# Averaged scores on 32-column tiles, local outputs on four 64 by 64 tiles, low parts of x ahead of weight pieces

**Trace summary.** How to read it: one execution, slowest core, us unless ns; L and a number is a source line. 1 busy time by engine, 2 the same in 40 slices (tenths; PEclk the granted TensorE clock), 3 DMA queues, 4 the chain that set the end, 5 groups by cost and what they waited for, 6 DMA issues and landing times.

```text
span 974.0 us, 20421 instructions
## 1 busy us (share of the span) xinstructions
PE 948.5 (97%) x7912; PEld 886.3 (91%) x7912; DVE 515.4 (53%) x1072; ACT 292.3 (30%) x759; POOL 139.0 (14%) x158
## 2 busy tenths in 40 slices
PE   5799999999999999999999999999999999999998
PEld 3789999899998999999999999999999999999997
DVE  8477555555655656565554544445445444444433
ACT  4556333332423333333334531111111111111111
POOL 5676010010000000010104840000000000000000
PEclk9999999999999999999999999999999999999999
DMA  9465221211211322212106530020010100100000
GB/s 256 146 183 174 74 70 49 85 52 49 95 48 42 95 67 75 61 59 72 47 7 198 164 100 1 1 65 1 0 65 0 65 0 0 65 0 0 32 0 32
DMA packets 31746, 63.16 MB, mean 65 GB/s; under 512 B 2992, under 2 KB 14256, under 8 KB 31664
## 3 DMA queue, kind: packets, MB, share of 16 engines
q1 hardware_dynamic: 31664, 62.02, 20.6%
HBM read 52.57 MB, written 9.44 MB: 64 GB/s over the span
## 4 chain that ended last, share of the span: by engine, by line
PE 91%; DVE 3%; POOL 2%; DMA 2%; issue 1%; ACT 1%; SPq 0%; ACTq 0%; DVEq 0%
PE ps L1025 51%; PE ps L1062 20%; PE ps L1045 14%; PE ps L976 2%; POOL w_lo L442 2%; PE ps L924 1%; DMA w_raw<-w 1%; PE ps L932 1%; PE ps L987 1%; PE ps L962 1%; DMA qk<-qk 1%; DVE h_lo L852 0%; DVE qk_d_early L699 0%; ACT w_hi L553 0%; ACT turned_early L532 0%
## 5 line engine op out<-in xcount | busy, mean ns | idle before, releaser
L1025 PE MATMUL ps<-x_hi,w_hi 128*128 128x288 f32 x768 | 232.9, 303 | 7.8 <-POOL x_lo L479 4.4
L1025 PE MATMUL ps<-x_lo,w_hi 128*128 128x288 f32 x768 | 227.2, 296 | 0.0
L1025 PE MATMUL ps<-x_hi,w_lo 128*128 128x288 f32 x768 | 226.4, 295 | 0.0
L604 ACT CAST h_hi<-hidden 128x288 fp32r<-128x288 f32 (+1 forms) x192 | 90.8, 473 | 383.7 <-DVE hidden L889 332.0
L852 DVE TENSOR_TENSOR h_lo<-hidden,h_hi 128x288 fp32r<-128x288 f32 (+1 forms) x192 | 113.1, 589 | 95.1 <-ACT h_hi L604 91.8
L1025 PEld LDWEIGHTS ps<-x_hi,w_hi 128*128 128x128 f32 x768 | 144.4, 188 | 12.2 <-issue 8.3
L1025 PEld LDWEIGHTS ps<-x_hi,w_lo 128*128 128x128 f32 x768 | 145.0, 189 | 0.0
L1025 PEld LDWEIGHTS ps<-x_lo,w_hi 128*128 128x128 f32 x768 | 144.8, 189 | 0.0
L887 DVE TENSOR_SCALAR gated<-ps,alpha_sb 128x384 f32<-128x384 f32 x96 | 59.3, 618 | 159.4 <-PE ps L1025 159.4
L1045 PE MATMUL ps<-h_hi,w_hi 128*128 128x288 f32 x384 | 115.5, 301 | 0.2
L1062 PE MATMUL ps<-w_lo,h_hi 128*128 128x512 f32 x288 | 113.2, 393 | 0.0
(11 more groups left out here) (128 smaller groups left out, 1435.5 us busy)
## 6 DMA issues: line engine op xcount, KB each, us to landing
w_raw<-w SPq DMA_DIRECT2D x68, 256.0 KB, 2.8
qk<-qk SPq DMA_DIRECT2D x30, 436.0 KB, 3.5
vsrc_one<-vsrc SPq DMA_DIRECT2D x29, 288.0 KB
vwin<-vwin SPq DMA_DIRECT2D x30, 192.0 KB, 2.4
y_t<-y_sb SPq DMA_DIRECT2D x8, 576.0 KB, 3.4
x_raw<-y_t SPq DMA_DIRECT2D x6, 768.0 KB, 5.7
out<-y_sb SPq DMA_DIRECT2D x5, 768.0 KB, 4.0
qk_early<-qk SPq DMA_DIRECT2D x2, 436.0 KB, 6.5
```

The costliest lines, as they stand in the source:

```text
L604: nc.scalar.copy(h_hi[r][:, 0:width], hidden[r][:, 0:width]).then_inc(h_hi_ready, 1)
L1025: mm = nc.tensor.matmul(out_ps, w[:, piece, 128 * k:128 * k + 128], x_parts[low][:, k, :], start=(k == 0 and n == 0), stop=(k == KC - 1 an ...
```

**Starting point.**

| what | value |
|---|---|
| time, median of 3 runs | 974.62 us (973.73 to 976.14) |
| profiled execution, its own time | 975.75 us |
| its span | 974.0 us |
| PE (TensorE matmul) busy | 948.5 us (97%) |
| PEld (TensorE weight load) busy | 886.3 us (91%) |
| DVE (VectorE) / ACT (ScalarE) / POOL (GpSimd) busy | 515.4 / 292.3 / 139.0 us |
| chain that ended last | PE 91%, DVE 3%, POOL 2%, DMA 2% |
| granted TensorE clock | 1.0 over the span |

**Computes.**

```python
q_d, k_d, v_d = (a.reshape(B, H, S // 4, 4, D).mean(axis=3) for a in (q, k, v))
out_d = sm_attn(q_d, k_d, v_d)                      # 144 averaged tokens
out_up = np.repeat(out_d, 4, axis=2)
mask = np.abs(pos[:, None] - pos[None, :]) < 4      # local band of 7 keys
out_local = softmax(where(mask, scale * q @ k.T, -1e9)) @ v
x = (out_up + out_local)                            # -> (2304, 512)
x = (silu(x @ w_gate) * (x @ w_val)) @ w_out        # 512 -> 1536 -> 512
h = x @ w_in                                        # 512 -> 2048
out = (maximum(h, 0) + alpha * minimum(h, 0)) @ w2_out
```

**Patch.** The averaged scores of a head, one matmul with 72 output partitions before, become three with 32, 32 and 8. The local outputs, six matmuls of 128 rows by 64 columns with 96 queries each, become twelve of 64 rows by 64 columns with 48 queries each; the block diagonal is two groups deep instead of four, the two row halves write to two PSUM banks, and the order of the queries, of the v windows and of the reads that add the parts up follows this. The wait for the copy of the transposed probabilities stands before the local outputs, since these now write to the bank that it reads. In mode 1 TensorE adds to a semaphore of its own ahead of the averaged scores and ahead of the local outputs; nobody waits for these two. At the start GpSimd does the low parts of x before weight pieces 2 to 5, and ScalarE does its piece 2 after the last two steps of pair 3. In two places not shown here the buffers `turned_alone` and `turned_one` take the same new shape as `turned_early`.

```diff
@@ -26,6 +26,10 @@
 TQ = TB // TILES
 GROUPS = 4
 GQ = TQ // GROUPS
+TILE_ROWS = 2
+ROW_GROUPS = GROUPS // TILE_ROWS
+HALF_Q = TB // TILE_ROWS
+ROW_Q = ROW_GROUPS * GQ
 SCORED = GQ
 GK = 32
 HQ = TB // FACTOR
@@ -40,7 +44,7 @@
 
 DOWN = TILES * GK
 STATS = 2 * TILES + 2
-DOWN_O = TB
+DOWN_O = HALF_Q
 
 
 TOKENS, DM = BATCH * SEQ, HEADS * HEAD
@@ -119,8 +123,12 @@
         def down_t_ps(mode, k):
             return bank(scores_ps[mode][k][1])[0:HQ, 0:2 * SEQ_D]
 
-        def att_ps(mode, k):
-            return bank(scores_ps[mode][k][0])
+        def att_ps(mode, k, r):
+            return bank(scores_ps[mode][k][r])
+
+        def att_both(mode, k):
+            n = scores_ps[mode][k][0]
+            return ps[:, n * BANK:(n + 2) * BANK].rearrange("p (r b) -> p r b", r=TILE_ROWS)[:, :, 0:HALF_Q].rearrange("p r (s f) -> p r s f", f=FACTOR)
 
         with ExitStack() as early:
             sb("first_pieces", [128, EARLY_HI, PIECE], where=early)
@@ -134,7 +142,7 @@
             x_f32_early = [sb(f"x_f32_early{k}", [128, TB], where=early) for k in range(1, PAIRS)]
             band_tmp = sb("band_tmp", [128, GROUPS, GK], BF16, where=early)
             flipped_early = [sb(f"flipped_early{k}", [128, 2 * TILES, GK], where=early) for k in range(1, PAIRS)]
-            turned_early = [sb(f"turned_early{k}", [128, 2 * TILES, GROUPS, GK], where=early) for k in range(2, PAIRS)]
+            turned_early = [sb(f"turned_early{k}", [128, 2 * TILES, ROW_GROUPS, GK], where=early) for k in range(2, PAIRS)]
             ident_bf = sb("ident_bf", [128, 128], BF16, where=early)
             first_max = sb("first_max", [128, PAIRS, STATS], where=early)
             first_neg = sb("first_neg", [HQ, PAIRS, 2], where=early)
@@ -232,6 +240,7 @@
         v_averaged_pool = sem("v_averaged_pool")
         x_lo_early = sem("x_lo_early")
         turned_zeroed = sem("turned_zeroed")
+        scores_begun = sem("scores_begun")
         scores_ready = sem("scores_ready")
         masked = sem("masked")
         local_max_found = sem("local_max_found")
@@ -249,6 +258,7 @@
         act_turned = sem("act_turned")
         down_turned = sem("down_turned")
         down_copied = sem("down_copied")
+        outputs_begun = sem("outputs_begun")
         att_ready = sem("att_ready")
         up_ready = sem("up_ready")
         x_added = sem("x_added")
@@ -484,10 +494,10 @@
             normalise(2, 2, 0)
             normalise(3, 3, 0)
             average_v(3)
-            split_rest(2)
             for k in range(PAIRS - 1):
                 split_x_lo(k)
-                split_rest(3 + k)
+            for j in range(POOL_PIECES, EARLY_PIECES):
+                split_rest(j)
             for k in range(PAIRS):
                 first, end = act_pieces(k), act_pieces(k + 1)
                 for j in range(first, min(first + 2, end)):
@@ -529,7 +539,7 @@
                     act.wait_ge(turned_zeroed, PAIRS)
                 for i in range(GROUPS):
                     rows = slice(GK * i, GK * i + GK)
-                    ins = nc.scalar.copy(turned[mode][k][rows, :, i, :], flipped[mode][k][rows, :, :])
+                    ins = nc.scalar.copy(turned[mode][k][rows, :, i % ROW_GROUPS, :], flipped[mode][k][rows, :, :])
                 ins.then_inc(act_turned, 1)
 
             def copy_down_t(a, k, mode):
@@ -566,14 +576,14 @@
             turn_local(0, 2, 0)
             split_x_hi(0, 0, 0, 0)
             copy_down_t(0, 2, 0)
-            first_weights_hi(2)
             turn_local(0, 3, 0)
             split_x_hi(1, 0, 1, 0)
             copy_down_t(0, 3, 0)
+            first_weights_hi(2)
+            split_x_hi(2, 0, 2, 0)
             first_weights_hi(3)
-            split_x_hi(2, 0, 2, 0)
+            split_x_hi(3, 0, 3, 0)
             first_weights_hi(4)
-            split_x_hi(3, 0, 3, 0)
             first_weights_hi(5)
             act.sem_inc(y02_copied, 4)
 
@@ -762,13 +772,14 @@
 
                 q = PAIRS * a + k
                 dve.wait_ge(att_ready, q + 1)
-                o = att_ps(mode, k)
                 if not mode and k:
                     dve.wait_ge(x_added, k)
-                nc.vector.tensor_scalar(up[:, :], o[:, DOWN_O:DOWN_O + HQ], 1.0 / FACTOR, None, ALU.mult).then_inc(up_ready, 1)
+                nc.vector.tensor_scalar(up[:, :], att_ps(mode, k, 0)[:, DOWN_O:DOWN_O + HQ], 1.0 / FACTOR, None, ALU.mult).then_inc(up_ready, 1)
                 dve.wait_ge(up_ready, q + 1)
-                nc.vector.tensor_tensor(x_f32[mode][k][:, :].rearrange("p (s f) -> p s f", f=FACTOR), o[:, 0:TB].rearrange("p (s f) -> p s f", f=FACTOR),
-                                        up[:, :].unsqueeze(2).to_broadcast([128, HQ, FACTOR]), ALU.add).then_inc(x_added, 1)
+                each = HALF_Q // FACTOR
+                nc.vector.tensor_tensor(x_f32[mode][k][:, :].rearrange("p (r s f) -> p r s f", r=TILE_ROWS, f=FACTOR), att_both(mode, k),
+                                        up[:, :].rearrange("p (r s) -> p r s", r=TILE_ROWS).unsqueeze(3).to_broadcast([128, TILE_ROWS, each, FACTOR]),
+                                        ALU.add).then_inc(x_added, 1)
 
             def split_x_lo(n, half, k, mode):
                 dve.wait_ge(x_hi_ready, n + 1)
@@ -917,7 +928,7 @@
             def local_scores(k, half, mode):
                 for t in range(TILES):
                     for i in range(GROUPS):
-                        first = TQ * t + GQ * i
+                        first = HALF_Q * (i // ROW_GROUPS) + ROW_Q * t + GQ * (i % ROW_GROUPS)
                         keys = TB + TB * half + first
                         for e in range(2):
                             rows = slice(HEAD * e, HEAD * e + HEAD)
@@ -927,10 +938,12 @@
                 return last
 
             def down_scores(k, mode):
-                for e in range(2):
-                    rows = slice(HEAD * e, HEAD * e + HEAD)
-                    last = nc.tensor.matmul(down_ps(mode, k, e), qk_d[mode][k][rows, 0:HQ], qk_d[mode][k][rows, KD0:AVERAGED],
-                                            start=True, stop=True)
+                for first in range(0, HQ, GK):
+                    end = min(first + GK, HQ)
+                    for e in range(2):
+                        rows = slice(HEAD * e, HEAD * e + HEAD)
+                        last = nc.tensor.matmul(down_ps(mode, k, e)[first:end, :], qk_d[mode][k][rows, first:end],
+                                                qk_d[mode][k][rows, KD0:AVERAGED], start=True, stop=True)
                 return last
 
             def pair_scores(a, k, half, mode):
@@ -947,6 +960,7 @@
                                          start=True, stop=True, skip_group_check=True)
                 if mode:
                     pe.wait_ge(qk_averaged, q + 1)
+                    pe.sem_inc(scores_begun, 1)
                     down_scores(k, mode)
                     local_scores(k, half, mode).then_inc(scores_ready, 1)
                 else:
@@ -969,13 +983,18 @@
                     pe.wait_ge(vwin_in[pr], 16 * (PAIRS // 2) * a + 16 * (k // 2))
                 else:
                     pe.wait_ge(vwin_in[k], 16)
-                o = att_ps(mode, k)
+                pe.wait_ge(down_copied, q + 1)
+                if mode:
+                    pe.sem_inc(outputs_begun, 1)
                 for t in range(TILES):
                     for e in range(2):
                         rows = slice(HEAD * e, HEAD * e + HEAD)
-                        nc.tensor.matmul(o[rows, t * TQ:(t + 1) * TQ].rearrange("p (i q) -> p i q", q=GQ), vwin_sb[mode][k][:, t, rows],
-                                         turned[mode][k][:, e * TILES + t, :, 0:GQ], start=True, stop=True)
-                pe.wait_ge(down_copied, q + 1)
+                        for r in range(TILE_ROWS):
+                            keys = slice(ROW_GROUPS * GK * r, ROW_GROUPS * GK * (r + 1))
+                            nc.tensor.matmul(att_ps(mode, k, r)[rows, t * ROW_Q:(t + 1) * ROW_Q].rearrange("p (i q) -> p i q", q=GQ),
+                                             vwin_sb[mode][k][keys, t, rows], turned[mode][k][keys, e * TILES + t, :, 0:GQ],
+                                             start=True, stop=True)
+                o = att_ps(mode, k, 0)
                 if mode or k < POOL_AVERAGES:
                     pe.wait_ge(v_averaged, q + 1)
                 else:
@@ -1130,7 +1149,7 @@
     by_token = v.reshape(BATCH, PAIRS, 2, SEQ, HEAD).transpose(0, 1, 3, 2, 4).reshape(BATCH, PAIRS, SEQ, 2 * HEAD)
     padded = np.pad(by_token, ((0, 0), (0, 0), (PAD, PAD), (0, 0)))
     windows = np.stack([padded[:, :, w:w + GK] for w in range(0, SEQ, GQ)], axis=2)
-    windows = windows.reshape(BATCH, PAIRS, 2, TILES, GROUPS, GK, 2 * HEAD).transpose(0, 2, 1, 4, 5, 3, 6)
+    windows = windows.reshape(BATCH, PAIRS, 2, TILE_ROWS, TILES, ROW_GROUPS, GK, 2 * HEAD).transpose(0, 2, 1, 3, 5, 6, 4, 7)
     vwin = windows.reshape(NB * PAIRS, 128, TILES, 2 * HEAD)
```

(4 more changed lines are left out.)

**Estimate beforehand.** TensorE was taken to bound the kernel; 0.21 us a pair over 28 pairs (5.9 us) plus about 0.9 us at the start summed to 6.8 us saved, giving 967.8 us, with a range from 963.0 to 973.5 us.

**Effect.** About level: a run takes 0.38% less time than it did.

| | kernel before | changed kernel |
|---|---|---|
| time, median of 11 runs each | 975.33 us (973.73 to 977.23) | 971.62 us (969.95 to 974.96) |
| profiled execution, its own time | 975.75 us | 971.96 us |
| its span | 974.0 us | 970.2 us |
| PE busy | 948.5 us | 945.4 us |
| PE records (matmuls) | 7912 | 8552 |

The ratio is 0.9962, with a 95% interval of 0.9953 to 0.9971: 3.7 us faster, where 6.8 us had been worked out.

What follows compares the result with a forecast made beforehand.

Steps and rivals of the forecast that it cites:

- The scores would save 0.13 us a pair: Averaged and local scores: both get 64 by 32 tiles, the drain between them goes, about 0.13 us saved a pair.
- The outputs would save 0.08 us a pair: Local outputs: 0.55 us falls to 0.26 to 0.30 us, a new drain costs about 0.15 us, about 0.08 us saved.
- The weight pieces behind it have slack: Start: the later weight pieces can come later without cost, since TensorE nowhere waited for weights; no size given.
- step 3: Start: GpSimd ends about 3 us sooner, VectorE's averaging becomes last at 30.69 us, about 0.9 us saved.
- The way to the slower side: Scores and outputs: added matmuls run one after another, 0.8 us a pair, about 996 us; chance of over 0.3% slower 0.10.

**Why the prediction was right on the scores, wrong on the outputs, and near on the start by luck.**

The changed kernel took 971.62 us against 975.33 us. The main cause is that the averaged scores now have the tile shape of the local scores behind them, 64 rows by 32 columns, so that TensorE no longer empties between the two: 0.105 us on each of 28 pairs, 2.9 us of the 3.7 us. A kernel with only this part is 5.7 us slower than before, because TensorE then stands 5 us at each of the two jumps back to the head of its long loop. With sixteen semaphore steps put ahead of that loop, which move its head in the instruction stream and do nothing else, it took 972.62 us against 976.54 us. That is 3.2 us by the ratio of 0.9967, and by its interval (0.9953 to 0.9982) it can be the whole gain.

The forecast was 6.8 us: 3.6 us for the scores, 2.2 us for the outputs and 0.9 us for the start. What came is 2.9 us, 0.1 us and about 0.8 us. So the term that failed is that of the outputs.

1. *The scores would save 0.13 us a pair, by a drain that goes away.* Right in mechanism, and measured at 0.105 us. A kernel that cut the averaged scores at 64 queries, with more parts but a shape that doesn't match, took 0.2 us more than before across a pair's scores (1.380 against 1.181 us). So the match matters, not the number of parts. The Trainium skill says so too, in TensorEngine Tiling (Array Packing), Key Properties: changing the tiling mode, not just the tile, drains the engine. The trace agrees, with 0.105 us for the change that went here and 0.14 us for the one that came in at the outputs.

2. *The outputs would save 0.08 us a pair, 2.2 us in all.* This is the step that failed: they saved 0.003 us (1.115 against 1.118 us), 0.1 us in all. The prediction put the local outputs on four tiles at 0.26 to 0.30 us, the new drain behind them at 0.15 us, and any change in the averaged outputs at nothing, against 0.55 us before. These terms by themselves give 0.10 to 0.14 us, not 0.08 us, so they were further off than the sum says. A kernel with the averaged outputs cut to 64 rows, so that all have one shape (and with one wait moved ahead of both parts), separates them: the local outputs alone take 0.385 us, 0.1 us more than forecast; the drain is the 0.11 us that the changed kernel has on top (0.495 us); and the averaged outputs, to which the prediction gave nothing, take 0.40 us after a change of shape, where they took 0.35 us before. So 0.90 us stand against 0.90 us. In that kernel the distance fell to 0.974 us: the four tiles would be worth 0.14 us a pair, but the change of shape takes all of it. Taking them back from the changed kernel, again with the sixteen steps, gave a ratio of 0.9959 to before, against 0.9962 with them: no difference.

3. *The layer would start 0.9 us sooner: GpSimd would end about 3 us sooner, and VectorE's averaging, done at 30.69 us, would be the last thing TensorE waits for.* The path was wrong. GpSimd's third low part of x ended 4.4 us sooner (27.19 against 31.60 us), and TensorE began at 29.08 us, while the averaging ran from 28.65 to 29.69 us. VectorE's semaphore steps behind the averaging don't wait for its result, and what releases TensorE is VectorE's own low part of x, done at 28.73 us. Over all profiles, the six with the old order began at 30.75 to 32.20 us (mean 31.4) and the twelve with the new one at 28.43 to 31.27 us (mean 29.7): 1.7 us sooner, not 0.9, and the profile of before happened to be the latest.

4. *The weight pieces behind it have slack, since TensorE nowhere waits for weights.* Wrong, and it made up for the error in step 3. In four pairs of kernels with three raw buffers that differ in this order alone, TensorE was 2.5 us ahead at the first layer matmul in the mean and 0.8 us at the 97th. It doesn't wait for weights there, but ScalarE does, for 21.1 us in 19 waits between 28 and 110 us, and its activations and the attention's exponentials stand behind these waits in the same queue. In the changed kernel a load could start only when GpSimd had done its postponed piece, at 29.87 us, so ScalarE's first activation of the layer came 4.51 us after the first layer matmul and not 3.25 us, and TensorE waited 1.9 us for the first normalised scores and not 0.9 us. With a fourth buffer for raw pieces the activation came after 3.26 us, ScalarE's waits fell to 8.5 us, and the changed kernel to 969.79 us. The fourth buffer gave nothing to the kernel before (975.17 against 975.55 us). How much of the loss in block 0 the pieces account for in all, and how much the fetching of instructions beside them, stays open, and so does what the reordering loses behind block 0 (1.0 us in the profile of the kernel with it alone).

What the reordering (GpSimd's low parts of x ahead of pieces 2 to 5) is worth in time is at the edge of the noise: 0.1 us alone (976.25 against 976.31 us), 0.8 us with the new scores beside it and 0.9 us with both new forms (from the ratios), and 1.4 us with four raw buffers, each of them give or take 1 us or more. The mean of 0.8 us is the forecast 0.9 us by luck, since a lead about twice the forecast one and a loss that was not forecast cancelled.

The way to the slower side, added matmuls that don't run beside the others, didn't happen: the averaged scores' twelve records started within 0.17 us.

**What to carry to other kernels.**

When small matmuls on parts of the array follow each other, count the changes of tile shape before the records: matching two neighbours gained 0.105 us each time here, and spreading the local outputs over four tiles, worth 0.14 us by itself, gained nothing where it brought a new mismatch. An engine that never waits for a stream can still be paced by it, through another engine whose queue has that stream's waits in front of work the first one needs; look at the waits of all engines before calling a stream slack. Compare such leads over several profiles: one profile of each kernel showed a lead of 3.1 us where all profiles together showed 1.7 us. When two variants of a looped kernel differ by several us, look at the gap at the jump first, and shift the loop head by some harmless instructions before believing the difference.

**What the runs showed of the hardware that I had not expected.**

- At each jump back to the head of its long loop TensorE stood 1.8 to 2.4 us, for "issue", and in two kernels 4.6 to 5.0 us. Sixteen semaphore steps ahead of the loop took one of these from 981.96 to 972.62 us, and the other from 981.28 to 972.07 us. In all 30 gaps, of the 15 kernels that keep the loop, one fetch of 8 KB starts 0.3 to 0.6 us into the gap; in the four long ones, and in no other, a fetch of 16 KB follows 2.1 to 2.4 us into it. The Trainium skill bears on it in Advanced Engine Details and Errata, ISA Cache: lines of 16 KB, 256 instructions each. The trace agrees in that it has fetches of 16 KB, beside those of 8 KB; which instruction starts a line no run here shows.
- The granted clock fell to 0.5, the 1.2 GHz level, for 3.4 us at the end of each of the four gaps of about 5 us, and in three profiles behind one gap of 2.1 us, while other gaps of 2.1 us, and some of 2.2 and 2.4 us, left it at 1.0.
- Writing out TensorE's loop removed its own gaps of 2.05 and 2.10 us and gained nothing (972.87 us), since two waits for GpSimd of 1.6 and 1.9 us came up 9 us later; written out on all engines, it gained 4.1 us against the changed kernel (967.49 against 971.62 us, in different comparisons; 5.1 us by the two ratios to before, 0.9910 and 0.9962).
- A semaphore step of VectorE passed a reduction of 1.04 us that was still running, and released TensorE 0.61 us before its end.
